# Attention inside a fused attention, expert and MLP kernel: the product of probabilities and values is turned, with values as the weights

## The chip, the cores and the metric

One core of a Trainium2 chip runs the whole program. The metric is the device time of one execution in microseconds (us), the median of several.

## The reference

Three stages follow one another: attention over a narrow window and block summaries, a top-1 mixture of experts, and an MLP. The change lies in the first and in the logits of the second.

```python
# attention: q, k, v are (2, 8, 768, 64)
k_sum = k.reshape(B, H, nb, 32, D).max(axis=3)
v_sum = v.reshape(B, H, nb, 32, D).mean(axis=3)
scores_l = scale * q @ k^T, kept where |i - j| < 16
scores_s = scale * q @ k_sum^T + log(32)
a = exp(scores_all - max); a = a / (sum(a) + 1e-9)
x = a @ concat([v, v_sum])                     # -> (1536, 512)
# experts
logits = x @ w_gate + modality_bias[modality_id]   # 8 experts
e_idx = argmax(logits); gate_w = softmax(logits)[e_idx]
out[e] = gate_w * (relu(x @ w1[e]) @ w2[e])
# MLP
h = out @ w_in; g = h * tanh(softplus(h)); y = g @ w_out
```

## The kernel before

The 1536 tokens are worked in 12 tiles of 128 rows. For each tile and each half of the 8 heads TensorE makes the scores, VectorE masks them and takes the maximum, ScalarE takes the exponents, TensorE turns the probabilities, ScalarE and VectorE copy them out of the accumulators, and TensorE multiplies them with the values: the 128 keys of the tile itself ("main") and 56 further keys of neighbours and block means ("side"). VectorE then scales x by the inverse sums, x goes to DRAM, TensorE turns it, ScalarE copies it, and TensorE makes the tile's logits one tile later. Tiles 1 to 3 also turn further keys. Each engine has a fixed order of work, and semaphores tie the engines together; the work on tile i+1 starts within tile i. After the last tile the logits of all tokens set the routing, and the experts and the MLP follow.

Of the kernel before, what the change touches and what calls it, by code (L numbers as in the profile page):

```python
# [14 lines left out]
ALU = mybir.AluOpType  # L15
ACT = mybir.ActivationFunctionType
AX = mybir.AxisListType
# [22 lines left out]
def bass_block_summary_attention__top1_moe__mish_mlp_kernel(  # L40
# [54 lines left out]
    with ExitStack() as ctx:  # L95
# [31 lines left out]
        def sa(name, shape, dt=F32):  # L127
            return sb(name, shape, dt, first)
# [21 lines left out]
        p_eps = sa("p_eps", [P, H])  # L150
        p_inv = sa("p_inv", [P, H])
        mean_w = sa("mean_w", [P, T, BLOCK])
# [52 lines left out]
        xT_first = sa("xT_first", [P, DC, P])  # L205
        hT_first = sa("hT_first", [P, FC, P])
        first.close()

# [12 lines left out]
        def w_split(f):  # L221
# [26 lines left out]
            twos_made ident_made before_made masks_made means_made small_loaded ids_loaded  # L248
            k_loaded0 k_loaded1 k_loaded2 kT_even_psum kT_odd_psum kT_copied kT_copied_dve sides_copied sums_made sums_spread sums_spread_act edge_zeroed
            v0_loaded0 v0_loaded1 v0_loaded2 v0_loaded3 v0_loaded4 v0_loaded5 v1_loaded side_zeroed0 side_zeroed1 vside_loaded0 vside_loaded1 probs_padded vsum_psum vsum_copied vsum_copied_dve  # L250
            q_loaded qT_psum qT_copied scores_psum scores_made exp_made
            pT_main_psum pT_side_psum pT_main_copied pT_side_copied pv_psum inv_made x_made x_stored
            xT_psum xT_copied logits_psum logits_made dve_step gate_cleared gate_exp rank_psum
            first_found first_ranked first_chosen first_placed first_rows first_rows_psum first_rows_kept slots_found gates_made slots_psum pool_step rows_found rows_psum gates_found gates_psum gates_kept rows_kept routed runs_made table_made starts_made
# [14 lines left out]
        def heads(ap):  # L269
            return ap.rearrange("p (h d) -> p h d", h=H)  # L270
# [23 lines left out]
        def _(sp):  # L294
# [50 lines left out]
            for g in range(3, G):  # L345
                sp.wait_ge(s["qT_psum"], g)
                load_queries(g)
                if g < 6:
                    load_values(T + 2 * (g - 3))
                    load_values(T + 2 * (g - 3) + 1)  # L350
                if g == 5:
                    load_sides(1)
                store_x(g - 3)

# [12 lines left out]
            def load_piece(e, c, p):  # L367
# [9 lines left out]
                else:  # L377
                    sp.dma_start(dst, src, cond=c, bounds_check="skip_entire_dma").then_inc(s[f"raw_loaded{p}"], 16)

            sp.wait_ge(s["first_chosen"], 1)  # L380
            e = sp.value_load(e_first[0:1, 0:1], min_val=0, max_val=E - 1)
# [38 lines left out]
        def _(pool):  # L420
# [65 lines left out]
            g.iota(e_num_i[:, :, :], pattern=[[0, G], [-1, E]], base=E, channel_multiplier=0).then_inc(s["tokens_numbered"], 1)  # L486
            g.iota(tab_i[:, :, :], pattern=[[0, E], [1, NTAB]], base=0, channel_multiplier=0).then_inc(s["tokens_numbered"], 1)
            for m in range(KB):
                sides(m)
# [139 lines left out]
        def _(pe):  # L629
# [69 lines left out]
            def weigh_values(i, kk):  # L699
                pe.wait_ge(s["pT_main_copied"], 2 * i + kk + 1)  # L700
                if kk == 0 and i > 0:

                    pe.wait_ge(s["x_made"], i)
                for hh in range(HG):
                    head = kk * HG + hh

                    pe.matmul(bank[:, OB, head * D:(head + 1) * D], pT_main[:, hh, :],  # L707
                              v_tile[i // T][:, i % T, head * D:(head + 1) * D], start=(hh == 0), stop=False, skip_group_check=True)
                pe.wait_ge(s["pT_side_copied"], 2 * i + kk + 1)
                for hh in range(HG // 2):  # L710
                    c = kk * HG // 2 + hh
                    last = pe.matmul(bank[:, OB, c * P:(c + 1) * P], pT_side[:, hh, :], v_side[i // T][:, i % T, c, :],  # L712
                                     start=False, stop=True, skip_group_check=True)
                last.then_inc(s["pv_psum"], 1)

            def transpose_x(i, qn):

                pe.wait_ge(s["qT_copied"], qn)
                pe.wait_ge(s["x_made"], i + 1)
                transposes(bank[:, TBK, :], x_tile[:, :], DC, s["xT_psum"])  # L720

            def logit(i):

                pe.wait_ge(s["xT_copied"], i + 1)
                for c in range(DC):
                    last = pe.matmul(bank[:, LB, LCOL:LCOL + E], xT_tile[:, c, :], wg[:, c, :], start=(c == 0), stop=(c == DC - 1))  # L726
                last.then_inc(s["logits_psum"], 1)
# [12 lines left out]
            transpose_q(1)  # L740
            pe.wait_ge(s["small_loaded"], 32)
            pe.wait_ge(s["probs_padded"], 1)
# [32 lines left out]
            def tile_step(i, is_first=False, more=2, m=None, keys_before=None, means_before=False):  # L775
# [21 lines left out]
                if m is not None:  # L797
                    pe.wait_ge(s["xT_copied"], i)
                    pe.wait_ge(s[f"k_loaded{m % KB}"], 16 * (m // KB + 1))
                    turn_keys(m, 0, TBK)  # L800
# [6 lines left out]
                if more >= 2:  # L807
                    if m is not None:
                        pe.wait_ge(s["kT_copied"], 2 * m + 2)
                    elif not is_first:  # L810

                        pe.wait_ge(s["xT_copied"], i)
                    transpose_q(i + 2)
# [4 lines left out]
                if m is not None:  # L818
                    pe.wait_ge(s["qT_copied"], i + 3)
                    turn_keys(m, 1, TBK)  # L820
                if more == 0:
                    turn_first()
                weigh_values(i, 1)
# [43 lines left out]

            first_hidden(0, 0)
            transpose_x(G - 1, G)
            first_hidden(0, 1)  # L870
            pe.wait_ge(s["logits_made"], G - 1)
            logit(G - 1)
            first_hidden(0, 2)
            first_hidden(0, 3)
# [153 lines left out]
        def _(act):  # L1028
# [43 lines left out]
            def keep_xT(i):  # L1072
                act.wait_ge(s["xT_psum"], i + 1)
                a.copy(xT_tile[:, :, :], bank[:, 7, :].rearrange("p (c n) -> p c n", n=P)).then_inc(s["xT_copied"], 1)

# [13 lines left out]

            def tile_step(i, is_first=False, more=2, m=None):  # L1090
                keep_main(i, 0)
                if not is_first:
                    exponents(i, 1)
                    keep_xT(i - 1)
                keep_main(i, 1)
                if m is not None:

                    keep_even_keys(m, 7)
                    keep_q(i + 2)
                if more >= 1:  # L1100
                    exponents(i + 1, 0)
                if m is None and more >= 2:
                    keep_q(i + 2)
# [38 lines left out]
            split_piece(0, 1)  # L1142
            first_slot()
            split_piece(0, 2)
            keep_xT(G - 1)
            split_piece(0, 3)
# [118 lines left out]
        def _(dve):  # L1265
# [38 lines left out]
            def keep_side(i, kk):  # L1304
                dve.wait_ge(s["exp_made"], 2 * i + kk + 1)
                d.tensor_scalar(p_eps[:, kk * HG:(kk + 1) * HG], p_sum[:, kk, :], EPS, None, ALU.add).then_inc(s["inv_made"], 1)
                dve.wait_ge(s["inv_made"], 4 * i + 2 * kk + 1)
                d.reciprocal(p_inv[:, kk * HG:(kk + 1) * HG], p_eps[:, kk * HG:(kk + 1) * HG]).then_inc(s["inv_made"], 1)
                dve.wait_ge(s["pT_side_psum"], 2 * i + kk + 1)

                d.tensor_copy(pT_side[:, :, :], bank[:, 5, 0:2 * P].rearrange("p (c n) -> p c n", n=P)).then_inc(s["pT_side_copied"], 1)

            def finish_x(i):
                dve.wait_ge(s["pv_psum"], 2 * i + 2)
                dve.wait_ge(s["inv_made"], 4 * i + 4)
                if i > 0:

                    dve.wait_ge(s["x_stored"], 16 * i)
                    dve.wait_ge(s["xT_psum"], i)
                d.tensor_tensor(heads(x_tile[:, :]), heads(bank[:, 6, :]),  # L1320
                                p_inv[:, :].unsqueeze(2).broadcast_to([P, H, D]), ALU.mult).then_inc(s["x_made"], 1)

            def keep_logits(i, scored):
                dve.wait_ge(s["logits_psum"], i + 1)

                dve.wait_ge(s["scores_psum"], scored)
                d.tensor_tensor(logits[:, i, :], bank[:, LOGIT_AT[0], LOGIT_AT[1]:LOGIT_AT[1] + E], bias[:, 0, i, :], ALU.add).then_inc(s["logits_made"], 1)

# [34 lines left out]
            done(d.tensor_copy(row[:, :], row_i[:, :]))  # L1363
            done(d.tensor_copy(slot_num[:, :], slot_num_i[:, :]))

            dve.wait_ge(s["masks_made"], 9)
# [52 lines left out]
            def tile_step(i, t_next, is_first=False, more=True, m=None):  # L1419
# [7 lines left out]
                if i == EARLY + 2:  # L1427
                    keep_first_rows()
                keep_side(i, 1)
                if more:  # L1430
# [9 lines left out]
                if m is not None:  # L1440
                    keep_odd_keys(m, 7)
                finish_x(i)
                if m is not None:
                    sum_keys(m)
# [24 lines left out]
            done(d.tensor_tensor(g_exp[:, 0], logits[:, :, :], top_all, ALU.subtract))  # L1469
            assert step[0] == GATE_STEP, step[0]  # L1470

            def per_expert(row, n):
# [229 lines left out]
```

## Time and profile before

| | |
|---|---|
| time, median of 3 | 598.68 us (598.46 to 600.0) |
| profiled execution | 597.62 us, span 595.8 us |
| TensorE busy | 555.2 us, 93% of the span |
| VectorE busy | 406.9 us, 68% |
| ScalarE busy | 287.5 us, 48% |
| GpSimd busy | 71.5 us, 12% |
| granted TensorE clock | 0.979 of full on average |

The span is the time from the first to the last instruction of the profiled execution. Busy shares are means over stages with different limits. "PE" is TensorE's matmul, "PEld" its weight load (which overlaps), "DVE" VectorE, "ACT" ScalarE, "POOL" GpSimd; L707 is line 707 of the kernel before. A float32 product is recorded as two matmuls, a transpose as one.

### The profile page before, as it was taken

How to read it: one execution, taken by the hardware profiler on the slowest of the kernel's cores; microseconds unless marked ns; L12 is line 12 of the kernel's file. 1: busy time of each engine (PE TensorE's matmuls, PEld its weight loads, DVE VectorE, ACT ScalarE, POOL GpSimd, SP SyncE). 2: the span in 40 equal slices, each digit the busy share in tenths (PEclk: the TensorE clock that was granted, in tenths of full speed). 3: DMA queues.
4: the chain of work that ended last, by engine and by line, in shares of the span. 5: the costliest groups of instructions: out<-in, count | busy, mean ns of one | idle time of the engine just before them, and what ended most of it. 6: DMA issues, size and time to landing. Idle time of an engine off the chain costs nothing.

```text
span 595.8 us, 9144 instructions
## 1 busy us (share of the span) xinstructions
PE 555.2 (93%) x2950; PEld 452.6 (76%) x2951; DVE 406.9 (68%) x883; ACT 287.5 (48%) x570; POOL 71.5 (12%) x145
## 2 busy tenths in 40 slices
PE   5699999998589999899999999999899999999994
PEld 3487788874477888778887777778688888888883
DVE  6756665868512334972338999999988878887873
ACT  4567687674111233752127566555544444544451
POOL 5100100003860010000040000000200000200002
PEclk9899999999879999999999999999999999999998
DMA  9945312570571001810020333210100000100001
GB/s 196 199 110 102 98 37 72 199 262 8 193 121 32 18 18 35 299 19 18 18 88 9 112 93 106 73 34 1 61 12 0 1 0 0 70 0 0 0 0 72
DMA packets 57630, 41.47 MB, mean 70 GB/s; under 512 B 33408, under 2 KB 47744, under 8 KB 57600
## 3 DMA queue, kind: packets, MB, share of 16 engines
q1 hardware_dynamic: 52912, 34.23, 21.2%
q0 software_dynamic: 2464, 6.83, 4.0%
q10 hardware_dynamic: 2224, 0.04, 0.2%
q8 instruction: 16, 0.26, 0.2%
q14 instruction: 14, 0.11, 0.1%
HBM read 38.32 MB, written 6.30 MB: 75 GB/s over the span
## 4 chain that ended last, share of the span: by engine, by line
PE 62%; DVE 15%; ACT 6%; issue 5%; DMA 4%; POOL 4%; SPq 2%; DVEq 1%; POOLq 0%; ACTq 0%
PE bank L996 14%; PE bank L982 13%; PE bank L946 9%; PE bank L926 7%; PE bank L632 5%; PE bank L707 3%; DVE w_split_all L1623 2%; PE bank L682 2%; ACT act_l L1217 2%; DVE act_r L1610 2%; DVE g_split L1636 2%; DVE act_e L1604 2%; PE bank L712 2%; ACT act_l L1219 2%; PE bank L726 2%
## 5 line engine op out<-in xcount | busy, mean ns | idle before, releaser
L996 PE MATMUL bank<-w_split_all,g_split 128*128 128x512 f32 x564 | 137.4, 393 | 2.1 <-ACT w_raw L1234 1.6
L982 PE MATMUL bank<-yT,w_split_all 128*128 (+1 forms) x576 | 138.6, 390 | 0.8 <-DVE w_split_all L1623 0.8
L996 PEld LDWEIGHTS bank<-w_split_all,g_split 128*128 128x128 f32 x564 | 104.7, 188 | 28.8 <-ACT g_split L1227 5.0
L982 PEld LDWEIGHTS bank<-yT,w_split_all 128*128 128x128 f32 x576 | 108.0, 188 | 23.7 <-issue 1.2
L1217 ACT ACTIVATE act_l<-act_e,twos 128x512 f32<-128x512 f32 x48 | 34.8, 724 | 74.2 <-DVE act_e L1604 74.2
L946 PE MATMUL bank<-e_split,hT_slot 128*128 128x512 f32 x288 | 70.5, 402 | 0.0
L1559 DVE TENSOR_SCALAR h_slot<-bank 128x512 f32<-128x512 f32 x24 | 16.4, 690 | 78.7 <-PE bank L926 78.7
L926 PE MATMUL bank<-e_split,xT_slot 128*128 128x512 f32 x288 | 69.0, 396 | 0.8 <-ACT xT_slot L1123 0.8
L926 PEld LDWEIGHTS bank<-e_split,xT_slot 128*128 128x128 f32 x288 | 55.2, 192 | 12.6 <-ACT xT_slot L1123 1.0
L946 PEld LDWEIGHTS bank<-e_split,hT_slot 128*128 128x128 f32 x288 | 54.7, 193 | 11.1
L1211 ACT ACTIVATE act_e<-bank 128x512 f32<-128x512 f32 x48 | 28.6, 596 | 46.8 <-PE bank L982 46.8
L1175 ACT CAST hT_slot<-bank 128x512 fp32r<-128x512 f32 x24 | 14.1, 587 | 64.5 <-PE bank L632 64.3
L603 POOL DMA_INDIRECT out_dram<-w_raw,token_now x12 | 12.3, 1024 | 267.8 <-DVE w_raw L1643 197.8
L1064 ACT ACTIVATE probs<-scores,neg_max 128x184 f32<-128x184 f32 x96 | 41.8, 441 | 0.8 <-DVE neg_max L1299 0.8
L1610 DVE SCALAR_TENSOR_TENSOR act_r<-act_e,act_l 128x512 f32<-128x512 f32 x48 | 33.2, 692 | 7.0 <-ACT act_l L1219 0.9
L1602 DVE TENSOR_SCALAR act_e<-act_e 128x512 f32<-128x512 f32 x48 | 20.7, 431 | 23.0 <-ACT act_e L1211 23.0
L1604 DVE SCALAR_TENSOR_TENSOR act_e<-act_e 128x512 f32<-128x512 f32 x48 | 33.3, 693 | 1.6
L1613 DVE SCALAR_TENSOR_TENSOR act_r<-act_r,act_l 128x512 f32<-128x512 f32 x48 | 33.2, 692 | 1.6
L1631 DVE SCALAR_TENSOR_TENSOR act_g<-act_e,bank 128x512 f32<-128x512 f32 x48 | 33.0, 688 | 1.7
L1299 DVE CUSTOM_DVE_ANT_0 scores<-bank,mask 128x184 f32<-128x184 f32 x96 | 27.8, 346 | 9.1 <-PE bank L682 9.1
L1636 DVE TENSOR_TENSOR g_split<-act_g,g_split 128x512 fp32r<-128x512 f32 x48 | 32.8, 684 | 0.7 <-ACT g_split L1227 0.7
L1332 DVE TENSOR_TENSOR e_split<-e_raw,e_split 128x1024 fp32r<-128x1024 f32 x28 | 32.7, 1224 | 0.7 <-issue 0.7
(241 smaller groups left out, 754.6 us busy)
## 6 DMA issues: line engine op xcount, KB each, us to landing
e_raw<-in_moe_w_dram SPq DMA_DIRECT2D x32, 512.0 KB
w_raw<-in_moe_w_in_dram SPq DMA_DIRECT2D x16, 256.0 KB, 2.7
w_raw<-in_moe_w_out_dram SPq DMA_DIRECT2D x16, 256.0 KB, 3.0
k_raw<-in_k_dram SPq DMA_DIRECT2D x6, 512.0 KB, 6.2
q_raw<-in_q_dram SPq DMA_DIRECT2D x12, 256.0 KB, 3.2
v_tile<-in_v_dram SPq DMA_DIRECT2D x12, 256.0 KB, 4.8
x_store<-x_tile SPq DMA_DIRECT2D x12, 256.0 KB, 2.1
v_side<-v_tile SPq DMA_DIRECT2D x8, 80.0 KB, 3.0
```

What stands on the lines that cost most here:

```text
L926: last = pe.matmul(bank[:, H0 + n, :], xT_slot[:, xp, c, :], e_split[:, 0, wp, c * F + n * 512:c * F + (n + 1) * 512], start=(c == 0 and k ...
L946: last = pe.matmul(bank[:, YB, :], hT_slot[:, hp, c, :], e_split[:, 1, wp, c * DM:(c + 1) * DM], start=(n == 0 and k == 0 and c == 0), sto ...
L982: last = pe.matmul(bank[:, HIDDEN_BANKS[f % 4], :], w_split(f)[:, wp, 0, c * P:(c + 1) * P], yT[:, yp, c, bass.ds(b * TB, TB)], start=(c = ...
L996: last = pe.matmul(bank[:, OUT0 + t, :], g_split[:, f % 2, gp, t * P:(t + 1) * P], w_split(f)[:, wp, 1, :], start=(f == 0 and gp == 0 and ...
L1064: last = a.activation(probs[:, kk, hh // 2, PROBS_OF[hh % 2]], scores[:, kk, hh, :], ACT.Exp, scale=-1.0, bias=neg_max[:, kk, hh:hh + 1], ...
L1217: a.activation(act_l[:, :], act_e[:, f % 2, :], ACT.Ln, bias=twos[:, :]).then_inc(s["act_step"], 1)
L1332: d.tensor_tensor(e_split[:, p // 4, 1, cols], e_raw[:, p, :], e_split[:, p // 4, 0, cols].bitcast(F32), ALU.subtract).then_inc(s["e_lo"], 1)
L1604: d.scalar_tensor_tensor(out=e, in0=e, scalar=2.0, in1=e, op0=ALU.add, op1=ALU.mult).then_inc(s["g_step"], 1)
L1610: d.scalar_tensor_tensor(out=act_r[:, :], in0=act_e[:, f % 2, :], scalar=2.0, in1=act_l[:, :], op0=ALU.add, op1=ALU.mult).then_inc(s["g_st ...
L1613: d.scalar_tensor_tensor(out=act_r[:, :], in0=act_r[:, :], scalar=-2.0, in1=act_l[:, :], op0=ALU.add, op1=ALU.mult).then_inc(s["g_step"], 1)
L1631: d.scalar_tensor_tensor(out=act_g[:, :], in0=act_e[:, f % 2, :], scalar=-1.0, in1=bank[:, HIDDEN_BANKS[f % 4], :], op0=ALU.mult, op1=ALU. ...
L1636: d.tensor_tensor(g_split[:, f % 2, 1, :], act_g[:, :], g_split[:, f % 2, 0, :].bitcast(F32), ALU.subtract).then_inc(s["g_lo"], 1)
```

## The change

For a pair of heads, the values (64 columns a head) become the weights, one head in columns 0 to 63 of the array and the other in columns 64 to 127, and the turned probabilities stream. The result is x turned already, not yet scaled. ScalarE copies it; the logits are made from these unscaled rows, 16 numbers for each 128 rows (8 experts for each of two heads), and VectorE scales the parts by each head's inverse sum, adds the heads, and adds the bias. TensorE turns the unscaled x back, and VectorE scales it on the way to DRAM, one tile later than before.

```diff
         def weigh_values(i, kk):
             pe.wait_ge(s["pT_main_copied"], 2 * i + kk + 1)
             if kk == 0 and i > 0:
-                pe.wait_ge(s["x_made"], i)
-            for hh in range(HG):
-                head = kk * HG + hh
-                pe.matmul(bank[:, OB, head * D:(head + 1) * D], pT_main[:, hh, :],
-                          v_tile[i // T][:, i % T, head * D:(head + 1) * D], start=(hh == 0), stop=False, skip_group_check=True)
+                pe.wait_ge(s["xT_copied"], i)
+            for c in range(HG // 2):
+                pair = kk * HG // 2 + c
+                for odd in range(2):
+                    rows = slice(odd * D, (odd + 1) * D)
+                    pe.matmul(bank[rows, OB, pair * P:(pair + 1) * P],
+                              v_tile[i // T][:, i % T, pair * P + odd * D:pair * P + (odd + 1) * D], pT_main[:, 2 * c + odd, :],
+                              start=(c == 0), stop=False, skip_group_check=True, tile_position=(0, odd * D))
             pe.wait_ge(s["pT_side_copied"], 2 * i + kk + 1)
-            for hh in range(HG // 2):
-                c = kk * HG // 2 + hh
-                last = pe.matmul(bank[:, OB, c * P:(c + 1) * P], pT_side[:, hh, :], v_side[i // T][:, i % T, c, :], ...)
+            for c in range(HG // 2):
+                pair = kk * HG // 2 + c
+                last = pe.matmul(bank[:, OB, pair * P:(pair + 1) * P], v_side[i // T][:, i % T, pair, :], pT_side[:, c, :], ...)
 
-        def transpose_x(i, qn):
+        def transpose_x(i, qn, at=TBK):
             pe.wait_ge(s["qT_copied"], qn)
-            pe.wait_ge(s["x_made"], i + 1)
-            transposes(bank[:, TBK, :], x_tile[:, :], DC, s["xT_psum"])
+            pe.wait_ge(s["xT_copied"], i + 1)
+            for c in range(DC):
+                last = pe.transpose(bank[:, at, c * P:(c + 1) * P], xT_tile[:, c, :], ident[:, :])
+            last.then_inc(s["x_psum"], 1)
 
         def logit(i):
             pe.wait_ge(s["xT_copied"], i + 1)
             for c in range(DC):
-                last = pe.matmul(bank[:, LB, LCOL:LCOL + E], xT_tile[:, c, :], wg[:, c, :], start=(c == 0), stop=(c == DC - 1))
+                last = pe.matmul(bank[:, LB, LCOL + 2 * E * c:LCOL + 2 * E * (c + 1)], xT_tile[:, c, :],
+                                 wg_pair[:, c, :, :].rearrange("p two e -> p (two e)"), start=True, stop=True)
 
# TensorE's tile_step: the next user of the bank of turned x waits for x_made where it waited for xT_copied
# TensorE after the last tile: logit, then transpose_x
-        transpose_x(G - 1, G)
-        first_hidden(0, 1)
         pe.wait_ge(s["logits_made"], G - 1)
         logit(G - 1)
+        first_hidden(0, 1)
+        transpose_x(G - 1, G, PS)
 
# ScalarE
         def keep_xT(i):
-            act.wait_ge(s["xT_psum"], i + 1)
-            a.copy(xT_tile[:, :, :], bank[:, 7, :]...).then_inc(s["xT_copied"], 1)
+            act.wait_ge(s["pv_psum"], 2 * i + 2)
+            a.copy(xT_tile[:, :, :], bank[:, 6, :]...).then_inc(s["xT_copied"], 1)
 
         def tile_step(i, ...):
+            if not is_first:
+                keep_xT(i - 1)
             keep_main(i, 0)
             if not is_first:
                 exponents(i, 1)
-                keep_xT(i - 1)
             keep_main(i, 1)
 
# VectorE
-        def finish_x(i):
-            dve.wait_ge(s["pv_psum"], 2 * i + 2)
+        def finish_x(i, at=7):
+            dve.wait_ge(s["x_psum"], i + 1)
...
-            d.tensor_tensor(heads(x_tile[:, :]), heads(bank[:, 6, :]), p_inv ..., ALU.mult)
+            d.tensor_tensor(heads(x_tile[:, :]), heads(bank[:, at, :]), p_inv[:, i % 2, :] ..., ALU.mult)
 
         def keep_logits(i, scored):
             dve.wait_ge(s["logits_psum"], i + 1)
+            dve.wait_ge(s["inv_made"], 4 * i + 4)
             dve.wait_ge(s["scores_psum"], scored)
-            d.tensor_tensor(logits[:, i, :], bank[...LOGIT_AT...E], bias[:, 0, i, :], ALU.add)
+            d.tensor_tensor(head_logits, bank[...LOGIT_AT...H * E], p_inv[:, i % 2, :] ..., ALU.mult).then_inc(s["parts_summed"], 1)
+            dve.wait_ge(s["parts_summed"], 2 * i + 1)
+            d.tensor_reduce(tile_logits, head_logits "p h e -> p e h", AX.X, ALU.add).then_inc(s["parts_summed"], 1)
+            dve.wait_ge(s["parts_summed"], 2 * i + 2)
+            d.tensor_tensor(logits[:, i, :], tile_logits, bias[:, 0, i, :], ALU.add).then_inc(s["logits_made"], 1)
 
         def tile_step(i, ...):
...
+            if not is_first:
+                finish_x(i - 1)
             keep_side(i, 1)
...
-            finish_x(i)
             if m is not None:
                 sum_keys(m)
# after the last tile: finish_x(G - 1, 5), behind the one-hot choice of the experts
```

## Rows read from the trace of the kernel before

**Rows 1.** Windows of a key tile and a settled tile: busy us by engine, clock.

```profile
core 0: us, PE busy (x) PEld busy (x) DVE busy (x) ACT busy (x) POOL busy (x), PEclk, DMA share, GB/s
47.10:56.90 9.80, 9.09 (x78) 7.89 (x77) 6.88 (x29) 6.94 (x22) 1.01 (x4) 1.00 0.39 82
...
90.47:98.22 7.75, 7.75 (x70) 6.99 (x69) 4.53 (x24) 5.59 (x20) 0.00 (x0) 1.00 0.23 67
```

**Rows 2.** Chain that ended last, block means and a tile: start us, us, what.

```profile
71.51 2.71 PE bank L659 x24
...
84.19 1.03 PE bank L707 x8
...
85.73 0.44 PE bank L632 x4
```

**Rows 3.** Timeline of the settled tile, ScalarE and VectorE: start us, us, what.

```profile
85.31 0.19 ACT L1064 ACTIVATION_READ_ACCUMULATOR probs<-scores,neg_max 128x1 f32 x1
...
89.06 0.17 DVE L1327 TENSOR_TENSOR logits<-bank,bias 128x8 f32<-128x8 f32 x1 [0.21 <-PE bank L726]
```

More of the change, by code:

```diff
@@ L150, in bass_block_summary_attention__top1_moe__mish_mlp_kernel @@
         p_eps = sa("p_eps", [P, H])
-        p_inv = sa("p_inv", [P, H])
         mean_w = sa("mean_w", [P, T, BLOCK])
@@ L206, in bass_block_summary_attention__top1_moe__mish_mlp_kernel @@
         hT_first = sa("hT_first", [P, FC, P])
+        p_inv = sa("p_inv", [P, 2, H])
+        wg_pair = sa("wg_pair", [P, DC, 2, E])
+        head_logits = sa("head_logits", [P, H, E])
+        tile_logits = sa("tile_logits", [P, E])
         first.close()
@@ L248, in bass_block_summary_attention__top1_moe__mish_mlp_kernel @@
             twos_made ident_made before_made masks_made means_made small_loaded ids_loaded
-            k_loaded0 k_loaded1 k_loaded2 kT_even_psum kT_odd_psum kT_copied kT_copied_dve sides_copied sums_made sums_spread sums_spread_act edge_zeroed
+            k_loaded0 k_loaded1 k_loaded2 kT_even_psum kT_odd_psum kT_copied kT_copied_dve sides_copied sums_made sums_spread sums_spread_act edge_zeroed wg_spread parts_summed
             v0_loaded0 v0_loaded1 v0_loaded2 v0_loaded3 v0_loaded4 v0_loaded5 v1_loaded side_zeroed0 side_zeroed1 vside_loaded0 vside_loaded1 probs_padded vsum_psum vsum_copied vsum_copied_dve
@@ L252, in bass_block_summary_attention__top1_moe__mish_mlp_kernel @@
             pT_main_psum pT_side_psum pT_main_copied pT_side_copied pv_psum inv_made x_made x_stored
-            xT_psum xT_copied logits_psum logits_made dve_step gate_cleared gate_exp rank_psum
+            x_psum xT_copied logits_psum logits_made dve_step gate_cleared gate_exp rank_psum
             first_found first_ranked first_chosen first_placed first_rows first_rows_psum first_rows_kept slots_found gates_made slots_psum pool_step rows_found rows_psum gates_found gates_psum gates_kept rows_kept routed runs_made table_made starts_made
@@ L352, in _ @@
                     load_sides(1)
-                store_x(g - 3)
+                if g > 3:
+                    store_x(g - 4)
             def load_chunk(f):
@@ L378, in load_piece @@
                     sp.dma_start(dst, src, cond=c, bounds_check="skip_entire_dma").then_inc(s[f"raw_loaded{p}"], 16)
+            store_x(G - 4)
             sp.wait_ge(s["first_chosen"], 1)
@@ L487, in _ @@
             g.iota(tab_i[:, :, :], pattern=[[0, E], [1, NTAB]], base=0, channel_multiplier=0).then_inc(s["tokens_numbered"], 1)
+            g.memset(wg_pair[:, :, :, :], 0.0).then_inc(s["wg_spread"], 1)
             for m in range(KB):
@@ L701, in weigh_values @@
                 if kk == 0 and i > 0:
-                    pe.wait_ge(s["x_made"], i)
-                for hh in range(HG):
-                    head = kk * HG + hh
-                    pe.matmul(bank[:, OB, head * D:(head + 1) * D], pT_main[:, hh, :],
-                              v_tile[i // T][:, i % T, head * D:(head + 1) * D], start=(hh == 0), stop=False, skip_group_check=True)
+                    pe.wait_ge(s["xT_copied"], i)
[6 more added lines that the diff above has]
+                                  start=(c == 0), stop=False, skip_group_check=True, tile_position=(0, odd * D))
                 pe.wait_ge(s["pT_side_copied"], 2 * i + kk + 1)
-                for hh in range(HG // 2):
-                    c = kk * HG // 2 + hh
-                    last = pe.matmul(bank[:, OB, c * P:(c + 1) * P], pT_side[:, hh, :], v_side[i // T][:, i % T, c, :],
+                for c in range(HG // 2):
+                    pair = kk * HG // 2 + c
+                    last = pe.matmul(bank[:, OB, pair * P:(pair + 1) * P], v_side[i // T][:, i % T, pair, :], pT_side[:, c, :],
                                      start=False, stop=True, skip_group_check=True)
                 last.then_inc(s["pv_psum"], 1)
-            def transpose_x(i, qn):
+            def transpose_x(i, qn, at=TBK):
                 pe.wait_ge(s["qT_copied"], qn)
-                pe.wait_ge(s["x_made"], i + 1)
-                transposes(bank[:, TBK, :], x_tile[:, :], DC, s["xT_psum"])
+                pe.wait_ge(s["xT_copied"], i + 1)
+                for c in range(DC):
+                    last = pe.transpose(bank[:, at, c * P:(c + 1) * P], xT_tile[:, c, :], ident[:, :])
+                last.then_inc(s["x_psum"], 1)
             def logit(i):
@@ L740, in _ @@
             transpose_q(1)
-            pe.wait_ge(s["small_loaded"], 32)
+            pe.wait_ge(s["wg_spread"], 3)
             pe.wait_ge(s["probs_padded"], 1)
@@ L797, in tile_step @@
                 if m is not None:
-                    pe.wait_ge(s["xT_copied"], i)
+                    pe.wait_ge(s["x_made"], i)
                     pe.wait_ge(s[f"k_loaded{m % KB}"], 16 * (m // KB + 1))
@@ L810, in tile_step @@
                     elif not is_first:
-                        pe.wait_ge(s["xT_copied"], i)
+                        pe.wait_ge(s["x_made"], i)
                     transpose_q(i + 2)
@@ L821, in tile_step @@
                 if more == 0:
+                    pe.wait_ge(s["x_made"], G - 1)
                     turn_first()
@@ L1072, in keep_xT @@
             def keep_xT(i):
-                act.wait_ge(s["xT_psum"], i + 1)
-                a.copy(xT_tile[:, :, :], bank[:, 7, :].rearrange("p (c n) -> p c n", n=P)).then_inc(s["xT_copied"], 1)
+                act.wait_ge(s["pv_psum"], 2 * i + 2)
+                a.copy(xT_tile[:, :, :], bank[:, 6, :].rearrange("p (c n) -> p c n", n=P)).then_inc(s["xT_copied"], 1)
             def spread_sums(b):
@@ L1143, in _ @@
             first_slot()
+            keep_xT(G - 1)
             split_piece(0, 2)
-            keep_xT(G - 1)
             split_piece(0, 3)
@@ L1307, in keep_side @@
                 dve.wait_ge(s["inv_made"], 4 * i + 2 * kk + 1)
-                d.reciprocal(p_inv[:, kk * HG:(kk + 1) * HG], p_eps[:, kk * HG:(kk + 1) * HG]).then_inc(s["inv_made"], 1)
+                d.reciprocal(p_inv[:, i % 2, kk * HG:(kk + 1) * HG], p_eps[:, kk * HG:(kk + 1) * HG]).then_inc(s["inv_made"], 1)
                 dve.wait_ge(s["pT_side_psum"], 2 * i + kk + 1)
                 d.tensor_copy(pT_side[:, :, :], bank[:, 5, 0:2 * P].rearrange("p (c n) -> p c n", n=P)).then_inc(s["pT_side_copied"], 1)
-            def finish_x(i):
-                dve.wait_ge(s["pv_psum"], 2 * i + 2)
+            def finish_x(i, at=7):
+                dve.wait_ge(s["x_psum"], i + 1)
                 dve.wait_ge(s["inv_made"], 4 * i + 4)
@@ L1318, in finish_x @@
                     dve.wait_ge(s["x_stored"], 16 * i)
-                    dve.wait_ge(s["xT_psum"], i)
-                d.tensor_tensor(heads(x_tile[:, :]), heads(bank[:, 6, :]),
-                                p_inv[:, :].unsqueeze(2).broadcast_to([P, H, D]), ALU.mult).then_inc(s["x_made"], 1)
+                d.tensor_tensor(heads(x_tile[:, :]), heads(bank[:, at, :]),
+                                p_inv[:, i % 2, :].unsqueeze(2).broadcast_to([P, H, D]), ALU.mult).then_inc(s["x_made"], 1)
             def keep_logits(i, scored):
                 dve.wait_ge(s["logits_psum"], i + 1)
+                dve.wait_ge(s["inv_made"], 4 * i + 4)
                 dve.wait_ge(s["scores_psum"], scored)
-                d.tensor_tensor(logits[:, i, :], bank[:, LOGIT_AT[0], LOGIT_AT[1]:LOGIT_AT[1] + E], bias[:, 0, i, :], ALU.add).then_inc(s["logits_made"], 1)
+                d.tensor_tensor(head_logits[:, :, :], bank[:, LOGIT_AT[0], LOGIT_AT[1]:LOGIT_AT[1] + H * E].rearrange("p (h e) -> p h e", e=E),
+                                p_inv[:, i % 2, :].unsqueeze(2).broadcast_to([P, H, E]), ALU.mult).then_inc(s["parts_summed"], 1)
+                dve.wait_ge(s["parts_summed"], 2 * i + 1)
+                d.tensor_reduce(tile_logits[:, :], head_logits[:, :, :].rearrange("p h e -> p e h"), AX.X, ALU.add).then_inc(s["parts_summed"], 1)
+                dve.wait_ge(s["parts_summed"], 2 * i + 2)
+                d.tensor_tensor(logits[:, i, :], tile_logits[:, :], bias[:, 0, i, :], ALU.add).then_inc(s["logits_made"], 1)
             def low_piece(r, p):
@@ L1364, in _ @@
             done(d.tensor_copy(slot_num[:, :], slot_num_i[:, :]))
+            dve.wait_ge(s["wg_spread"], 1)
+            for odd in range(2):
+                d.tensor_copy(wg_pair[odd * D:(odd + 1) * D, :, odd, :], wg[odd * D:(odd + 1) * D, :, :]).then_inc(s["wg_spread"], 1)
             dve.wait_ge(s["masks_made"], 9)
@@ L1441, in tile_step @@
                     keep_odd_keys(m, 7)
-                finish_x(i)
-                if m is not None:
                     sum_keys(m)
@@ L1470, in _ @@
             assert step[0] == GATE_STEP, step[0]
+            finish_x(G - 1, 5)
             def per_expert(row, n):
```

## Prediction

> The change acts in the attention stage. In a settled tile TensorE sets the pace: it is busy for all of 7.75 us, while ScalarE works 5.59 us and VectorE 4.53 us; in a tile that also turns keys TensorE is idle for 0.7 of 9.80 us [rows 1].
>
> What shrinks is the product of the main probabilities and the values: 1.03 us for half a tile's heads [rows 2]. Its eight weight loads of 128 columns pace it, since the streams have only 64. After the change eight loads of 64 columns go with streams of 128 columns, two heads side by side. That neighbours in different columns overlap is seen in the block means: 24 products of 256 columns took 2.71 us, 0.113 each, while a transpose that streams 128 columns takes 0.11 [rows 2]. So I estimate 0.5 us for a half, 1.0 us saved per tile. Side products, turns of x and logits keep their number.
>
> Part of it is given back. ScalarE must now copy x before the main probabilities; that copy (0.59 us) delays the exponents of the second half, which before ended at 85.50, just before TensorE needed them (85.73) [rows 2, 3]. I put the new wait at 0.4 us, so a settled tile gains 0.6 us, and seven of them 4.2 us. The three key tiles gain about 0.4 each, because scaling x leaves VectorE's chain there; the first tile 0.5, the last 0.3. That sums to 6.2 us. The logits of a tile, one VectorE operation of 0.17 us [rows 3], become three dependent ones, about 0.65 us; after the last tile this eats what the shorter way to the logits gives, and I take off another 0.7 us for it and for stalls around the early routing.
>
> The strongest way to slower: the halves don't overlap or a 64-column load costs as much as a wide one; then nothing is saved, and the copy and longer logits cost about 0.2 us a tile, giving 601 us.
>
> I predict 593.2 us, range 590.5 to 596.8; faster 0.85, the same 0.08, slower 0.07.

## The result, and the profile after

The change made the kernel slower.

| | before | after |
|---|---|---|
| median of 18 runs each | 599.14 us (594.79 to 600.58) | 602.66 us (599.72 to 605.47) |
| ratio | 1 | 1.0066, 95% interval 1.0046 to 1.0085 |
| span of the profiled execution | 595.8 us | 600.6 us |
| TensorE busy | 555.2 us | 553.9 us |
| granted TensorE clock, mean | 0.979 | 0.970 |

TensorE has a little less to do, and yet the program ends later. The windows of the changed kernel that answer to [rows 1] follow: the second and third key tile, cut from one turn of x to the next, and a settled tile. The columns are the window, its length, the busy time of each engine with its instructions, the granted clock, the DMA share and the rate.

```profile
core 0: us, PE busy (x) PEld busy (x) DVE busy (x) ACT busy (x) POOL busy (x), PEclk, DMA share, GB/s
46.18:57.05 10.87, 8.64 (x79) 6.96 (x78) 7.50 (x31) 6.95 (x22) 1.01 (x4) 1.00 0.37 75
57.05:74.86 17.81, 12.71 (x78) 10.41 (x77) 7.91 (x33) 6.93 (x22) 1.56 (x5) 0.71 0.29 64
93.48:100.73 7.25, 7.25 (x71) 6.13 (x70) 4.94 (x27) 5.60 (x21) 0.00 (x0) 1.00 0.27 75
```

The settled tile is shorter: 7.25 us for 7.75. The key tiles, 9.80 us before, take 10.87 and 17.81 us. In the long one the granted clock averaged 0.71, and TensorE was busy for 12.71 us with the same work that took it 8.64 us in the tile before it.

The chain that ended last shows what stands in the long key tile (start us, us, what). SPq is the queue from which SyncE issues DMAs; L326 loads values, L319 and L321 copy side rows.

```profile
51.33 0.37 SPq L303
51.74 0.58 SPq L326
52.37 4.35 DMA v_tile<-in_v_dram
56.80 0.60 SPq L319
57.44 0.61 SPq L321
58.09 0.61 SPq L319
58.75 0.62 SPq L321
59.42 3.11 DMA x_store<-x_tile
62.65 0.70 DVE x_tile L1332
63.40 1.11 PE bank L644 x4
64.51 1.53 PE bank L688 x8
...
72.60 0.37 PE bank L702 x2
72.97 0.82 PE bank L688 x8
```

SyncE issues queries and values, waits until the values have landed (4.35 us), issues the copies of the side rows (2.4 us), and only then issues the store of x, which takes 3.11 us to land. VectorE scales the next tile into the same single buffer of x, so it waits for that store; TensorE wants the bank that the scaling frees and waits too. When it goes on, the four turns of keys (L644) take 1.11 us, and 0.67 us in the tile before; eight score products (L688) take 1.53 us, and 0.82 us again from 72.97 on.

The waits of VectorE and TensorE, from the timeline of the changed kernel (in brackets the idle time before, and what ended it):

```profile
47.90 0.69 DVE L1332 TENSOR_TENSOR x_tile<-bank,p_inv 128x512 f32<-128x512 f32 x1 [1.25 <-DMA x_store<-x_tile]
...
62.65 0.69 DVE L1332 TENSOR_TENSOR x_tile<-bank,p_inv 128x512 f32<-128x512 f32 x1 [5.14 <-DMA x_store<-x_tile]
```

```profile
48.64 0.66 PE L644 MATMUL bank<-ident,k_raw 128*128 128x128 f32 x4 [1.21 <-DVE x_tile L1332]
...
63.40 1.11 PE L644 MATMUL bank<-ident,k_raw 128*128 128x128 f32 x4 [5.10 <-DVE x_tile L1332]
```

The granted clock in windows of 4 us each around the long wait:

```profile
56.00:60.00 4.00, 1.80 (x14) 1.56 (x14) 1.50 (x9) 1.30 (x5) 0.00 (x0) 1.00 0.40 55
60.00:64.00 4.00, 0.60 (x3) 0.60 (x4) 1.25 (x4) 0.00 (x0) 0.00 (x0) 0.82 0.40 94
64.00:68.00 4.00, 4.00 (x21) 3.26 (x20) 1.17 (x8) 2.09 (x5) 0.00 (x0) 0.50 0.02 4
68.00:72.00 4.00, 4.00 (x22) 3.34 (x23) 2.95 (x7) 1.66 (x9) 0.88 (x4) 0.50 0.46 131
72.00:76.00 4.00, 4.00 (x35) 3.21 (x33) 2.72 (x13) 2.75 (x11) 0.68 (x2) 0.90 0.01 2
```

TensorE stood idle from about 58.3 to 63.40, its clock fell to the lower of its two levels (1.2 GHz) towards the end of that, and it came back to 2.4 GHz between 72 and 73, after 9 us of busy records. The Trainium skill ("TensorE: Matmul & The Clock Gate", section "What's actually happening") says that the gate knows only these two rates and takes the lower one after idleness; the trace agrees, with 1.00 and 0.50.

The rows of a settled tile in the chain, and of the block means, answer to [rows 2]:

```profile
79.56 2.71 PE bank L665 x24
...
96.95 0.59 PE bank L714 x8
97.54 0.64 PE bank L720 x4
...
99.66 0.59 PE bank L714 x8
100.25 0.64 PE bank L720 x4
100.89 0.44 PE bank L729 x4
```

The kernel before had, for one tile's two halves (product, then side product):

```profile
84.19 1.03 PE bank L707 x8
85.23 0.50 PE bank L712 x4
...
89.03 0.94 PE bank L707 x8
89.97 0.50 PE bank L712 x4
```

The turned product takes 0.59 us for half a tile, where the old one took 1.03 and 0.94. The Trainium skill ("TensorEngine Tiling (Array Packing)", "When to Use Tiling") names just this swap, with the columns divided in two, for a streamed side of 64 columns or fewer; the trace agrees that it pays, by a factor of 1.6 to 1.7. The side product behind it rose from 0.50 to 0.64 us, with an idle piece before its weight load (0.17 us, ended by "issue") that it did not have:

```profile
90.23 0.52 PEld L720 LDWEIGHTS bank<-pT_side,v_side 128*128 128x128 f32 x4 [0.17 <-issue]
```

The same page ("Key Properties") says that a change of tiling mode drains the engine, which fits that piece; no run here isolates it. The side product itself was turned too: the values are now its weights, with as many columns loaded and streamed as before.

VectorE's rows that answer to [rows 3], in the timeline, show the three operations of a tile's logits:

```profile
89.75 0.22 DVE L1340 TENSOR_TENSOR head_logits<-bank,p_inv 128x64 f32<-128x64 f32 x1 [0.21 <-PE bank L736]
90.01 0.27 DVE L1343 TENSOR_REDUCE tile_logits<-head_logits 128x8 f32<-128x64 f32 x1
...
90.31 0.17 DVE L1345 TENSOR_TENSOR logits<-tile_logits,bias 128x8 f32<-128x8 f32 x1
```

They span 89.75 to 90.48, 0.73 us in place of 0.17.

### The profile page after: what moved, and what is told of

Same layout as the page of the kernel before. It is cut to its first block, busy times and chain, and to the rows that moved or that the text cites. A ratio compares the mean times of both kernels' runs of the same rounds, so it can differ in the third digit from the quotient of the medians.

```text
span 600.6 us, 9168 instructions
## 1 busy us (share of the span) xinstructions
PE 553.9 (92%) x2950; PEld 445.2 (74%) x2951; DVE 412.4 (69%) x909; ACT 287.8 (48%) x570; POOL 71.6 (12%) x146
## 4 chain that ended last, share of the span: by engine, by line
PE 61%; DVE 14%; ACT 7%; DMA 6%; issue 5%; POOL 4%; SPq 3%; DVEq 1%; POOLq 0%; ACTq 0%
PE bank L1008 14%; PE bank L994 13%; PE bank L958 9%; PE bank L938 7%; PE bank L638 4%; DVE w_split_all L1646 2%; PE bank L688 2%; PE bank L720 2%; ACT act_l L1230 2%; DVE act_r L1633 2%; PE bank L714 2%; DVE g_split L1659 2%; DVE act_e L1627 2%; ACT act_l L1232 2%; SPq L326 2%
```

## Experiments

All three shared the runs of the kernel before, whose median on that chip was 596.75 us; the ratios are what compares.

### The store of x issued ahead of the loads

This gives SyncE the order of issues that it has in the kernel before, and leaves the turned product as it is.

```diff
             for g in range(3, G):
+                if g > 3:
+                    store_x(g - 4)
                 sp.wait_ge(s["qT_psum"], g)
                 load_queries(g)
...
                 if g == 5:
                     load_sides(1)
-                if g > 3:
-                    store_x(g - 4)
```

> The changed kernel, with the store of a tile of x issued ahead of the next loads of queries, values and side rows instead of behind them. Theory: the changed kernel lost its gain because scaling x waits until the single buffer of x is stored, and that store is issued behind the loads; in the trace VectorE waited 1.25 and 5.14 us for it, TensorE then waited 1.21 and 5.10 us, and its granted clock was 0.50 for the following 8 us. Then both waits vanish, the three key tiles take about 9.8 us each instead of 9.78, 10.87 and 17.98, and the time is about 593.4 us (602.66 - 9.3), faster than before by about 0.9%. Rival: the freed bank itself is the trouble, since the turn of the next keys now waits for VectorE's scaling and not for ScalarE's copy, so that the key tiles stay above 10.8 us with a prompt store; the time is then 600 us or more.

Measured: 592.7 us median, ratio to the kernel before 0.9931 (95% interval 0.9908 to 0.9955), so 4.1 us faster than before, 0.7% where about 0.9% was expected. The windows of the same two key tiles and of a settled tile:

```profile
45.95:55.73 9.78, 8.62 (x78) 6.94 (x77) 7.49 (x31) 6.95 (x22) 1.00 (x4) 1.00 0.47 107
55.73:65.51 9.78, 8.63 (x78) 6.95 (x77) 7.50 (x31) 6.95 (x22) 1.55 (x5) 1.00 0.46 90
91.38:98.61 7.23, 7.23 (x70) 6.10 (x69) 4.92 (x27) 5.58 (x21) 0.00 (x0) 1.00 0.26 74
```

VectorE is idle for 0.17 us before it scales x in these key tiles, and what ends that is the turn of x, no longer a store:

```profile
46.58 0.69 DVE L1332 TENSOR_TENSOR x_tile<-bank,p_inv 128x512 f32<-128x512 f32 x1 [0.17 <-PE bank L729]
56.37 0.69 DVE L1332 TENSOR_TENSOR x_tile<-bank,p_inv 128x512 f32<-128x512 f32 x1 [0.17 <-PE bank L729]
```

Both waits are gone and the clock stays at 1.00 in these tiles; one wait for a store is left near the end of the attention stage, 1.24 us at 122.13. The theory holds. The rival, that the bank freed by VectorE holds the key tiles anyway, falls.

### Only the side rows moved behind the store

```diff
-                if g == 5:
-                    load_sides(1)
                 if g > 3:
                     store_x(g - 4)
+                if g == 5:
+                    load_sides(1)
```

> The changed kernel, with only one thing moved: the copies of side rows, which wait until all values of the second batch have landed, are issued behind the store of x in place of ahead of it; queries and values stay ahead of the store. Theory that the wait for the side rows is most of the loss: VectorE's long wait of 5.14 us falls under 1.5 us, TensorE's clock stays at 1.00 there, the first wait of 1.25 us stays, and the time is about 595 us. Rival, that the loads of values ahead in the queues delay the store's landing whatever the order of the side rows: the wait stays near 3 us or more and the clock falls again, 598 to 601 us.

Measured: 592.07 us, ratio 0.9919 (0.9887 to 0.9951). The scaling of x in the same tiles:

```profile
46.61 0.69 DVE L1332 TENSOR_TENSOR x_tile<-bank,p_inv 128x512 f32<-128x512 f32 x1 [0.17 <-PE bank L729]
56.58 0.69 DVE L1332 TENSOR_TENSOR x_tile<-bank,p_inv 128x512 f32<-128x512 f32 x1 [0.34 <-DMA x_store<-x_tile]
```

The long wait shrank from 5.14 to 0.34 us and the clock stayed up, so the side rows ahead of the store, with the wait for the values in front of them, are what mattered. One miss: I expected the first wait of 1.25 us to stay, but it was absent, though nothing ahead of it had changed. There the store, issued at 42.19, landed in time, while in the changed kernel's profile it was issued at 42.28, in the same place behind the loads, and took 5.50 us to land. So the order alone does not set that first wait; what does is not shown. The two mended kernels can't be told apart by their times, since the intervals overlap.

### The kernel before, with only the late store

```diff
 # the kernel before
-                store_x(g - 3)
+                if g > 3:
+                    store_x(g - 4)
...
+            store_x(G - 4)
             sp.wait_ge(s["first_chosen"], 1)
```

> The kernel before, without the turned product, with only the order of the stores as the change has it: the store of a tile of x is issued one step later, behind the next loads. Theory that this order by itself stalls a kernel with one buffer of x: VectorE waits for the store in the key tiles (about 5 us in the first and 8 in the second, since here scaling comes at the end of the tile), TensorE's clock falls, and the time rises to 608 us or more. Rival, that the loss belongs to the turned product and not to the order: 599 us, as before.

Measured: 617.84 us, ratio 1.037 (1.0328 to 1.0411). The scaling of x in the key tiles:

```profile
47.04 0.69 DVE L1322 TENSOR_TENSOR x_tile<-bank,p_inv 128x512 f32<-128x512 f32 x1 [3.48 <-DMA x_store<-x_tile]
67.39 0.69 DVE L1322 TENSOR_TENSOR x_tile<-bank,p_inv 128x512 f32<-128x512 f32 x1 [8.71 <-DMA x_store<-x_tile]
```

I had expected about 5 and 8 us for these two waits. The order alone costs 3.7%, without the turned product. It costs more here than in the changed kernel: VectorE waited 26.5 us for stores in all, in 8 of 12 tiles, against 6.4 us in 2 tiles. Here x is still scaled at the end of its own tile, so the scaling is due sooner after the late store: in the first key tile at 43.56 us, with the store issued at 42.48, where in the changed kernel it was due at 46.65 us, with the store issued at 42.28.

## Why the prediction was wrong

I forecast 593.2 us, a gain of 5.5 us, for a product that really became cheaper; measured were 602.66 us beside 599.14.

**The main cause is the order of the DMA issues, not the arithmetic.** The change also holds these lines of SyncE's loop, which the diff ahead of the prediction leaves out:

```diff
                 load_queries(g)
...
                 if g == 5:
                     load_sides(1)
-                store_x(g - 3)
+                if g > 3:
+                    store_x(g - 4)
```

So a tile of x is stored one step later, and with that behind the next loads of queries and values and, once, behind the copies of side rows, which themselves wait until all values have landed. There is one buffer of x, so VectorE could not scale the next tile until the store had landed: it waited 1.25 and 5.14 us, and TensorE 1.21 and 5.10 us behind it. With the order of issues that the kernel before has, and the turned product as it is, the kernel took 592.7 us beside 596.75 of the kernel before (ratio 0.9931, where the change as made had 1.0066); with only the side rows moved behind the store it took 592.07 us. The old product with only the late store took 617.84 us. So with the old order of issues the turned product makes the kernel 0.7% faster, and the late store slows the kernel with either product.

**The loss adds up from the traces.** From the turn of x in one tile to the next, the three key tiles took 9.78, 10.87 and 17.81 us in the changed kernel and 9.78 us each in the run with the old order of issues. The difference is 1.09 + 8.03 = 9.12 us; the routing of the tokens began 9.35 us later. By the ratios of the times, 1.0066 against 0.9931, the loss is about 8 us. Of the 8.03 us, 4.96 lie between the turn of x and the next turn of keys, which is the wait (6.35 us against 1.39). The other 3.07 come after it, where the same work up to the next turn of x took 11.46 us against 8.39, at a clock of mostly 0.50. So the lower clock added more than half as much again to the long wait that brought it on. The 1.09 us of the second key tile are less certain: the wait behind them was absent too in the run that moved only the side rows, where that store stood behind the same loads.

**The step that failed: "the three key tiles gain about 0.4 each, because scaling x leaves VectorE's chain there".** Against 9.82 us a tile in the kernel before, the three took 9.78, 10.87 and 17.81 us. I followed the engines and left out the DMA queue: the wait for the store stands in the forecast at nothing, and it is what made two of the tiles longer. The timeline of the kernel before already showed side rows being copied and the store of x issued only behind them:

```profile
56.36 0.60 SPq L316 DMA_DIRECT2D v_side<-v_tile  x1
...
58.97 0.63 SPq L343 DMA_DIRECT2D x_store<-x_tile  x1
```

```profile
63.53 0.69 DVE L1320 TENSOR_TENSOR x_tile<-bank,p_inv 128x512 f32<-128x512 f32 x1
```

There the next scaling came at 63.53 us and had time; in the changed kernel it was due at 57.6. The reason given in that step was wrong too. With the old order of issues, and no such wait, the key tiles took 9.78 us each, so they gained next to nothing: the chain that ended last still runs through the scaling of x there (0.70 us, now ahead of the next turn of keys) and through the three operations of the logits (0.7 us, now ahead of VectorE's copy of the keys).

**The gain of a settled tile was right in size, by terms that were wrong.** I put 1.0 us for the product less 0.4 us for a wait on the exponents, 0.6 in all; measured was 7.75 to 7.25 us, 0.50. The product saved 0.79 us (1.03 + 0.94 became 2 x 0.59). The side products, which I held to be unchanged, gave back 0.28 us (2 x 0.50 became 2 x 0.64). The wait on the exponents showed in two tiles only, 0.23 us each, where other copies had made ScalarE late (after the block means, and at the end of the stage), and not in the settled tile from 93.48. Over seven settled tiles 0.50 us would make 3.5 us, an estimate; with the old order of issues the routing began 4.01 us earlier than in the kernel before.

**The overlap of column halves, on which the sum rested, held.** Eight weight loads and streams went at 0.59 us, where one without overlap of neighbours would take about 0.9 (eight passes at the 0.11 us of a transpose that streams as many columns; two passes over 512 columns each took 0.86 us in the changed kernel, which is 0.11 us per 128 columns as well). The strongest way to slower that I named, that the halves don't overlap, was the wrong worry.

**The way from the last tile to the routing** was level within half a microsecond, as I had assumed when I let the longer logits eat the shorter way to them: from the last product of probabilities and values to the copy of the ranks 6.5 us before and 6.2 us after.

## What to carry to other kernels

When a result is made later in a tile, ask of its store what is ahead of it in the issuing queue, which of that waits for something, and who waits for the buffer; a single buffer turns a late store into a stall of the engines. In a queue that issues in order, put the store that frees a buffer ahead of loads that are needed a tile later. A cheaper product is worth its saving only if its neighbours keep theirs: count what the products before and after it lose when the array's columns are divided differently.

## What the hardware showed that I had not expected

- In an idle stretch of 5 us the granted clock fell to 0.50, and it stayed there for about 9 us after the stretch, though TensorE's records show it busy throughout (4.00 of 4.00 us from 64 to 68 and from 68 to 72). It cost 3.07 us on top of the wait.
- Weight loads of 64 columns took 137 ns each in the records and those of 128 columns 192 ns, and a half tile's product fell from 1.03 to 0.59 us.
- A full-width product right behind one with divided columns took 0.64 us in place of 0.50, with 0.17 us of idle time before its weight load; its operands had changed places too, and no run parts the two.
